# Another order of the steps behind each stage, a second bank for up products, and narrower stationary tiles, in a recurrence fused with two expert layers

**Trace summary.** One profiled execution on the slowest core, in us unless ns is written; L12 is line 12 of the kernel. 1 busy time (PEld: TensorE's weight loads), 2 busy tenths in 40 slices (PEclk: granted clock), 3 DMA queues, 4 the chain that ended last, 5 costly groups with the idle time before them and its releaser, 6 DMA issues.

```text
span 1318.1 us, 47002 instructions
## 1 busy us (share of the span) xinstructions
PE 1233.2 (94%) x21600; PEld 1073.2 (81%) x21600; DVE 507.5 (39%) x869; ACT 439.9 (33%) x1032; POOL 135.1 (10%) x145
## 2 busy tenths in 40 slices
PE   3768999999999999999999999999999999999998
PEld 3667888988978988887888888897898888888787
DVE  4655423523523433433343342352352343432010
ACT  2553333323333333332333323423323333333211
POOL 5452100001000100000010000000100010000000
PEclk9879999999999999999999999999999999999999
DMA  7245111112110211220211211211111021100000
GB/s 233 57 128 178 51 30 52 41 38 63 42 36 28 62 44 31 58 62 19 59 55 25 60 34 41 61 41 36 51 39 53 23 61 49 34 23 6 6 11 11
DMA packets 73876, 66.90 MB, mean 51 GB/s; under 512 B 47888, under 2 KB 56848, under 8 KB 73296
## 3 DMA queue, kind: packets, MB, share of 16 engines
q1 hardware_dynamic: 73680, 63.89, 16.8%
HBM read 56.00 MB, written 3.93 MB: 45 GB/s over the span
## 4 chain that ended last, share of the span: by engine, by line
PE 90%; DVE 6%; ACT 2%; issue 1%; POOL 1%; DMA 0%; SPq 0%; ACTq 0%; DVEq 0%; POOLq 0%
PE bank L536 26%; PE bank L416 19%; PE bank L581 16%; PE bank L556 8%; PE bank L565 7%; PE bank L432 4%; PE bank L439 3%; PE bank L455 2%; PE bank L484 2%; PE bank L500 2%; DVE t_b L742 1%; DVE nf L731 1%; PE bank L445 1%; DVE t_b L732 1%; DVE xt_b L734 1%
## 5 line engine op out<-in xcount | busy, mean ns | idle before, releaser
L581 PE MATMUL bank<-w_out,gt 128*128 128x320 f32 x768 | 233.9, 432 | 0.0
L739 DVE TENSOR_TENSOR t_b<-bank,level 128x512 bf16<-128x512 f32 x120 | 82.3, 686 | 264.2 <-PE bank L416 264.2
L581 PEld LDWEIGHTS bank<-w_out,gt 128*128 128x128 f32 x768 | 133.2, 189 | 34.4
L536 PE MATMUL bank<-x_hi,w_in_hi 128*128 128x256 f32 x576 | 127.9, 330 | 12.8 <-ACT gt L671 11.9
L671 ACT ACTIVATE gt<-bank 128x256 f32<-128x256 f32 x192 | 73.7, 384 | 197.6 <-PE bank L536 197.3
L795 DVE TENSOR_TENSOR h_t<-bank,h_t 128x256 f32<-128x256 f32 x144 | 61.1, 424 | 181.3 <-PE bank L536 180.7
L603 ACT ACTIVATE x_b<-bank 128x512 bf16<-128x512 f32 x120 | 71.0, 592 | 175.8 <-PE bank L416 175.8
L536 PEld LDWEIGHTS bank<-x_hi,w_in_hi 128*128 128x128 f32 x576 | 85.4, 188 | 36.1 <-ACT gt L671 21.4
L556 PE MATMUL bank<-x_t,w_exp 128*128 128x256 f32 x432 | 112.0, 395 | 0.9 <-ACT gt L603 0.9
L565 PE MATMUL bank<-h_t,w_mid 128*128 128x256 f32 x432 | 98.2, 382 | 0.7 <-DVE h_t L795 0.7
L536 PE MATMUL bank<-x_hi,w_in_lo 128*128 128x256 f32 x576 | 98.8, 279 | 0.0
(11 more groups left out here) (109 smaller groups left out, 1981.0 us busy)
## 6 DMA issues: line engine op xcount, KB each, us to landing
st<-bk SPq DMA_DIRECT2D x24, 512.0 KB, 3.9
dec<-wdec SPq DMA_DIRECT2D x24, 260.0 KB, 2.9
ak<-a_in SPq DMA_DIRECT2D x48, 128.0 KB, 3.9
v<-rv_in SPq DMA_DIRECT2D x24, 256.0 KB, 2.7
r<-rv_in SPq DMA_DIRECT2D x24, 256.0 KB, 2.8
tv<-vt_in SPq DMA_DIRECT2D x48, 80.0 KB, 2.6
vu<-vt_in SPq DMA_DIRECT2D x48, 80.0 KB, 2.7
out<-gt SPq DMA_DIRECT2D x24, 160.0 KB, 1.9
```

The costliest lines, as they stand in the source:

```text
L536: final = nc.tensor.matmul(o, w[:, k, m * PB:(m + 1) * PB], x[:, k, :], start=(i == 0), stop=(i == len(parts) - 1))
L581: final = nc.tensor.matmul(bank[P_DOWN[t]][:, 0:DM], gt[:, at:at + PB], w_out2[:, m, :], start=(m == 0), stop=(m == M2 - 1))
L739: nc.vector.tensor_tensor(t_b[:, :, :], pt(P_T), wide(level_mask[x]), ALU.mult).then_inc(e_t, 1)
```

**Starting point.**

- time, median of 3: 1318.42 us
- the profiled execution: 1319.83 us, span 1318.1 us
- TensorE matmul busy: 1233.2 us (94%)
- VectorE, ScalarE busy: 507.5 us, 439.9 us
- TensorE idle for named waits, 120 to 1230 us: 32.5 us
- TensorE busy in 400 to 600 us: 193.35 of 200 us
- PE, step ru of one g (L439, timeline, 30 of its 32): 1.04 us
- VectorE, scaling part 2 of one g (L720, two): 1.39 us
- VectorE, eviction of one level (L739): 0.68 us
- granted TensorE clock, mean: 0.991

**Computes.**

```
for t in range(S):                       # B,H,S,D = 4,8,768,40
    y[:, :, t] = einsum('bhd,bhde->bhe', r_t, state)
    Sa = einsum('bhde,bhe->bhd', state, a_t)
    state = state * w_t[:, :, None, :] - einsum('bhd,bhe->bhde', Sa, b_t) + einsum('bhd,bhe->bhde', v_t, k_t)
x = y.transpose(0, 2, 1, 3).reshape(3072, 320)
h = maximum(maximum(x @ w1, x @ w2), x @ w3)      # 320 -> 768
x2 = h @ w_out                                    # 768 -> 320
u = x2 @ w_in                                     # 320 -> 2048
out = (u * tanh(softplus(u))) @ w_out2            # 2048 -> 320
```

**Modification.** A list SLOT gives for each of the 16 stages what stands behind it, in that order. The portions move from stages 1, 3, 5, ... 15 to 0, 2, 5, 7, 9, 11, 13, 14; u moves from stage 2 to 1, s from 4 to 3, ru from 5 to 4, bt from 13 to 14, behind the portion, as does kt; the scaling stands behind the portion of its stage. VectorE makes t_b and xt_b before nf in stage n. Up product 1 of a unit writes bank 6. The stationary tiles of s and s0 have 40 columns instead of 64, and their results are read on 40 partitions of each half. VectorE's clearing moves behind stage n of the first step, r is loaded before v, and the weights' landing has three semaphores. The diff, cut to its core:

```diff
@@
         bank = [ctx.enter_context(nc.psum_tensor(f"bank{i}", [PB, 512], F32)) for i in range(8)]
         P_X, P_XT, P_T, P_C, P_D = range(5)
         P_E = (5, 6, 7)
-        P_UP, P_DOWN = 5, (6, 7)
+        P_DOWN = (6, 7)
+
+        def up_bank(m):
+            return 6 if m == 1 else 5
+
 
         def pt(i):
             return bank[i][:, :].rearrange("p (n c) -> p n c", n=NPP)
@@
             PREP += [("t", k), ("g", k)]
         for k in range(NN):
             PREP += [("r", k), ("c", k)]
-        CHAIN = {0: "z", 2: "u", 4: "s", 5: "ru", 6: "y"}
-        NEXT = {8: "s0", 10: "ak", 12: "rv", 13: "bt", 14: "kt"}
+
+
+        SLOT = ("z P", "u", "P", "s", "ru", "P", "y", "P", "s0", "P", "ak", "P", "rv", "P", "P bt kt", "")
+        CHAIN, NEXT = ("z", "u", "s", "ru", "y"), ("s0", "ak", "rv", "bt", "kt")
         SCALE = {9: 0, 10: 1, 11: 2, 12: 3}
-        FILLED = (0, 2, 4, 6, 8, 10, 11, 12, 13, 14, 15)
-
-
-        FILLED = (1, 3, 5, 7, 9, 11, 13, 15)
+        FILLED = [i for i, steps in enumerate(SLOT) if "P" in steps.split()]
 
         def parts(atoms, n):
             return [atoms[len(atoms) * i // n:len(atoms) * (i + 1) // n] for i in range(n)]
@@
             run("ready", 0, 0)
             for i, (kind, k) in enumerate(PREP):
                 run(kind, 0, k)
-                if i in NEXT and NEXT[i] != "s0":
-                    run(NEXT[i], 0, 0)
+                for step in SLOT[i].split():
+                    if step in NEXT and step != "s0":
+                        run(step, 0, 0)
                 if i in SCALE:
                     run("scale", 1, SCALE[i])
             for g in range(NS):
@@
                 for i, (kind, k) in enumerate(PREP):
                     if g + 1 < NS:
                         run(kind, g + 1, k)
-                    if i in CHAIN and not (CHAIN[i] == "s" and last(g)):
-                        run(CHAIN[i], g, 0)
-                    if i in CHAIN and CHAIN[i] == "s" and last(g) and g + 1 < NS:
-                        run("wipe", g, 0)
-                    if i in NEXT and g + 1 < NS and not (NEXT[i] == "s0" and last(g)):
-                        run(NEXT[i], g + 1, 0)
+                    if (g, i) == (2, 0):
+                        run("xs", 0, 0)
+                    for step in SLOT[i].split():
+                        if step in CHAIN and not (step == "s" and last(g)):
+                            run(step, g, 0)
+                        if step == "s" and last(g) and g + 1 < NS:
+                            run("wipe", g, 0)
+                        if step in NEXT and g + 1 < NS and not (step == "s0" and last(g)):
+                            run(step, g + 1, 0)
+                        if step == "P" and u >= 0:
+                            for kind_, m, j in PORTIONS[(g % 2) * len(FILLED) + FILLED.index(i)]:
+                                run(kind_, u + (kind_ == "xs"), (m, j))
                     if i in SCALE and g + 2 < NS:
                         run("scale", g + 2, SCALE[i])
-                    if u >= 0:
-                        if (g % 2, i, u) == (0, 0, 0):
-                            run("xs", 0, 0)
-                        for kind_, m, j in PORTIONS[(g % 2) * len(FILLED) + FILLED.index(i)] if i in FILLED else ():
-                            run(kind_, u + (kind_ == "xs"), (m, j))
-                    elif 1 <= i <= CUTS:
+                    if u < 0 and 1 <= i <= CUTS:
                         run("cut", 0, g * CUTS + i - 1)
                 if u >= 0 and g % 2:
                     run("store", u, 0)
@@
 
             load_dec(0)
             load_st(0)
+            load_r(0)
             load_v(0)
-            load_r(0)
             load_vt(0)
             load_st(1)
             load_raw(0)
@@
 
             STRAIGHT = [(pp, h) for pp in range(NPP) for h in range(2)]
 
-            def stacked(bk, sums, n, start="each"):
+            def stacked(bk, sums, n, start="each", out=HALF):
 
                 for pp, h in STRAIGHT:
                     fresh = start == "each" or (start == "first" and pp == 0)
-                    final = nc.tensor.matmul(pt(bk)[HALF[h], pp, 0:n], kb[:, h, pp, :], sums[:, h, pp, 0:n],
+                    m = out[h].stop - out[h].start
+                    final = nc.tensor.matmul(pt(bk)[out[h], pp, 0:n], kb[:, h, pp, 0:m], sums[:, h, pp, 0:n],
                                              start=fresh, stop=True, skip_group_check=start != "each")
                 return final
 
@@
                 if kind == "s0":
                     pe.wait_ge(t0_ok, ONE + g)
                     for pp, h in STRAIGHT:
-                        final = nc.tensor.matmul(pt(P_C)[HALF[h], pp, 0:D], tv[HALF[h], h, pp, :], eye[HALF[h], 0:D], start=True, stop=True)
+                        final = nc.tensor.matmul(pt(P_C)[USED[h], pp, 0:D], tv[HALF[h], h, pp, 0:D], eye[HALF[h], 0:D], start=True, stop=True)
                     final.then_inc(p_s0, 1)
 
             def chain(kind, g):
@@
                     pe.wait_ge(e_kt, ONE + g + 1)
                     pe.wait_ge(e_ak, ONE + g + 1)
                     pe.wait_ge(vt_landed, ONE + 64 * (g + 1))
+                    if g == 0:
+                        pe.wait_ge(s_zero, NZERO)
                     pe.wait_ge(t0_ok, ONE + g)
                     for pp, h in STRAIGHT:
                         final = nc.tensor.matmul(pt(P_C)[HALF[h], pp, 0:D], ak[g % 2][:, h, pp, :], tv[:, h, pp, 0:D], start=True, stop=True)
@@
                     crossed(P_C, xf, zt, D).then_inc(p_u, 1)
                 if kind == "s":
                     pe.wait_ge(e_u, ONE + 2 * g + 2)
-                    stacked(P_D, vu, D).then_inc(p_s, 1)
+                    stacked(P_D, vu, D, out=USED).then_inc(p_s, 1)
                 if kind == "ru":
                     pe.wait_ge(e_u, ONE + 2 * g + 2)
                     crossed(P_C, ut, r[g % 2], C).then_inc(p_ru, 1)
@@
                     final.then_inc(p1, 1)
                 if kind == "x2":
                     if (m, j) == (0, 0):
-                        pe.wait_ge(w_landed, ONE + 16 * 4)
+                        pe.wait_ge(wm_landed, ONE + 16 * 2)
                         pe.wait_ge(e1, ONE + u * M1 + M1)
                     for k in range(j * M1 // 2, (j + 1) * M1 // 2):
                         final = nc.tensor.matmul(bank[P_E[m]][:, 0:NT], w_mid[:, k, m * PB:(m + 1) * PB],
@@
                 if kind == "up":
                     if m == 0:
                         pe.wait_ge(e2, ONE + u * KT + KT)
-                    else:
-                        pe.wait_ge(m_g, ONE + u * M2 + m)
-                    in_halves(bank[P_UP][:, 0:NT], w_hi["w_in2"], w_lo["w_in2"], x2_hi, x2_lo, m).then_inc(p3, 1)
+                    elif m > 1:
+                        pe.wait_ge(m_g, ONE + u * M2 + (1 if m == 2 else m))
+                    in_halves(bank[up_bank(m)][:, 0:NT], w_hi["w_in2"], w_lo["w_in2"], x2_hi, x2_lo, m).then_inc(p3, 1)
                 if kind == "down":
                     if m == 0:
-                        pe.wait_ge(w_landed, ONE + 16 * 5)
+                        pe.wait_ge(wo_landed, ONE + 16)
+                        pe.wait_ge(m_g, ONE + u * M2 + 2)
                     pe.wait_ge(m_g, ONE + u * M2 + m + 1)
                     for t in range(TT):
                         at = m % GT * NT + t * PB
@@
                     final.then_inc(e_kt, 1)
                 if kind == "s0":
                     act.wait_ge(p_s0, ONE + ends(g))
-                    copy(s0[:, :, 0:D], pt(P_C)[:, :, 0:D]).then_inc(e_s0, 1)
+                    for rr in USED:
+                        final = copy(s0[rr, :, 0:D], pt(P_C)[rr, :, 0:D])
+                    final.then_inc(e_s0, 1)
                 if kind == "z":
                     act.wait_ge(p_z, ONE + g + 1)
                     copy(zt[:, :, 0:D], pt(P_C)[:, :, 0:D]).then_inc(e_z, 1)
@@
                     act.wait_ge(p3, ONE + u * M2 + m + 1)
                     act.wait_ge(p4, ONE + u * M2 + max(m + 1 - GT, 0))
                     act.wait_ge(stored, ONE + u * 16 * TT)
-                    nc.scalar.activation(gt[:, m % GT * NT:(m % GT + 1) * NT], bank[P_UP][:, 0:NT], ACT.Mish).then_inc(m_g, 1)
+                    nc.scalar.activation(gt[:, m % GT * NT:(m % GT + 1) * NT], bank[up_bank(m)][:, 0:NT], ACT.Mish).then_inc(m_g, 1)
                 if kind == "down" and m == M2 - 1:
                     act.wait_ge(p4, ONE + u * M2 + M2)
                     for t in range(TT):
@@
 
             def clear():
 
-                for t in (zt, s0):
-                    nc.vector.memset(t[:, :, D:C], 0.0)
+                nc.vector.memset(zt[:, :, D:C], 0.0)
+                nc.vector.memset(s0[:, :, :], 0.0)
                 for t in (kb, tv):
                     nc.vector.memset(t[:, :, :, D:C], 0.0)
                 for h, rr in enumerate(HALF):
@@
 
             def run(kind, g, x):
                 if kind == "ready":
+                    dve.wait_ge(s_const, NC_FIRST)
```

(24 more changed lines are left out.)

**Effect.** The kernel now needs 2.8% more time.

The changed kernel took 1357.08 us (1353.35 to 1359.39, 4 runs), the kernel before 1318.63 us beside it: 1.0282 times as long, 95% interval 1.0251 to 1.0313. The profiled execution took 1357.27 us with a span of 1355.5 us, 37.4 us over the span before.

The account below looks back on a forecast made before the run. TensorE was taken to bound the kernel: 1318.4 - 31 - 2 - 3 + 33 + 21 + 23 = 1359 us, shaded to 1356, 8 times in 10 between 1326 and 1372; slower 0.80.

Parts of the forecast that it names:

- TensorE bounds the kernel: From 120 to 1230 us TensorE is busy about 97%; only waits removed from or added to its stream count.
- Waits removed, 31 us: TensorE no longer waits at the seed (15.7 us), products 1 and 2 for the Mish (10.9), the last correction (4.3).
- The state's operations before level t 1, 33 us: VectorE does the state step's operations before that level's eviction: TensorE waits 1.5 us, 22 times, 33 us added.
- The transposed copies, 21 us: Before z, ScalarE's copies of bt and kt outlast TensorE's work: 0.8 to 1.2 us, 21 times, 21 us added.
- The scaling, 23 us: Scales behind the portion delay evictions of t 4 (about 1.4 us) and r 0 (0.7) in 11 even steps: 23 us.
- The 40-column tiles, 3 us: Narrower weights may shorten the 22 state products by a guessed 3 us; those of s0 expose a VectorE eviction.
- The start, 2 us gained: Product n no longer waits for the clearing, which moves behind it and delays the first level: some 2 us gained.
- The rival, that only a quarter of the 77 us of added waits shows: Products around delayed evictions cover more, so removed waits win: about 1303 us; faster by over 0.2% was given 0.16.
- The shading by 3 us, as queues rarely line up at their worst: The whole kernel's summed time of 1359 us was lowered to 1356, expecting queues seldom to meet at their worst.

**Why the prediction was right, and where it missed.**

The forecast was 1356 us (1326 to 1372) and slower with a chance of 0.80; measured were 1357.08 us, 1.0282 of the time before (1.0251 to 1.0313). The main cause is the order in the queues of VectorE and ScalarE. Three pieces of work came to stand between a TensorE product and the product that needs its result: the state's four operations before the eviction of level t 1, eight transposed copies with too little TensorE work before z, and the scaling behind a portion and so before two evictions. With all three places put right, and the rest of the change kept, the kernel took 1274.86 us instead of 1357.08. With the old order of steps, portions and scaling put back into the changed kernel it took 1290.10 us: the new order costs 67 us, and the rest of the change gains 29 us.

**TensorE bounds the kernel, so only its waits and its own work count: right.** The span grew by 37.4 us, which is 48.5 us more idle time and 11.1 us less busy time of TensorE. VectorE's busy time moved by 5 us of 508 and would explain nothing.

**Waits removed, 31 us: right.** The seed's waits for xt_b (15.7 us), those of up products for the Mish (10.9) and that for the correction's eviction behind kt (4.3) are gone but for 0.6 us. Yet part of the credit was misplaced. The step laid the seed's 15.7 us to the portion of expert work that now stands ahead of it; in the run with the old list in the changed kernel, and so no portion there, putting xt_b before nf in VectorE's queue alone left 3.8 us.

**The state's operations before level t 1, 33 us: right.** The forecast was 1.5 us in each of 22 steps. TensorE's waits for that level's eviction in the trace after are 1.60 us in 20 steps, 32.0 us, and 5.2 us in the two steps without portions. With VectorE's four operations put behind the eviction, and TensorE's order kept, the kernel took 1316.02 us, so 41 us were this place in the queue. The profiles have 32.8 us less idle time of TensorE for it (the 37.2 us of waits went, 3.8 us of others came in the two steps without portions) and 9.9 us less busy time, which the step had not counted.

The page "TensorE: Matmul & The Clock Gate" of the Trainium skill, section "Architectural detail: the array is 16× 32×32, not 1× 128×128", says that ScalarE and VectorE work their instructions in strict order. By that rule a level that is ready can't pass the state's pair. The trace agrees: t_b started at 457.89 us, right behind the pair's end, though its product had been ready for about 1.7 us.

**The transposed copies, 21 us: right.** The forecast was that z waits 0.8 to 1.2 us for ScalarE's copies of bt and kt in 21 steps; measured were 21.5 us in 21 waits, 1.16 us where they stand behind an output copy, 0.81 us where they don't and 1.8 us in the last step. With both transposes ahead of the portion the kernel took 1330.81 us.

**The scaling, 23 us: right mechanism, a little too much.** The scaling behind the portion was to delay the eviction of the last level (t 4) by 1.4 us, and the trace has 1.24 in 10 steps, 12.3 us; that of the first correction (r 0) by 0.7, and the trace has 0.59, 5.9 us. That is 18.2 us, in 10 even steps and not 11, as the last even step with first-layer products (g 22) has no step g + 2 to scale for. With the scaling ahead of the portion the kernel took 1333.68 us.

**The 40-column tiles, 3 us: the term was mis-sized.** The step gave them 3 us as a guess. TensorE's busy time in the two products fell by 13.8 us: s from 24.9 to 18.1, s0 from 24.3 to 17.3. For s0 the step foresaw that a VectorE eviction would show, and it does, as 3.7 us of new waits for a level, one behind each s0. The net is near 10 us, by these rows; no run changed the tiles alone. The groups of s, before and after (count, then busy us and mean ns):

```profile
L432 PE MATMUL bank<-vu,kb 128*64 128x40 f32 x704 | 24.9, 230 | 0.0
...
L439 PE MATMUL bank<-vu,kb 128*40 128x40 f32 x704 | 18.1, 209 | 0.1
```

The trace before held a hint. There the weight loads of 32 instructions with a 64-column tile took 1.01 us whether 40 columns were moved (s) or 64 (rv with kb), so the moving side didn't set the pace. With 40-column tiles they took 0.69 us. Two weight loads before and one after:

```profile
439.17 1.01 PEld L432 LDWEIGHTS bank<-vu,kb 128*64 128x64 f32 x32
446.43 1.01 PEld L432 LDWEIGHTS bank<-rvu,kb 128*64 128x64 f32 x32
...
454.98 0.69 PEld L439 LDWEIGHTS bank<-vu,kb 128*40 128x40 f32 x32
```

On this the Trainium skill, page "TensorE: Matmul & The Clock Gate", section "LDWEIGHTS (loading the stationary operand)", says that a weight load's time goes by the columns of the tile and not by its rows. The trace agrees: s (128 rows) and s0 (64 rows) both came to 0.69 us, 0.68 times as long with 0.625 times the columns.

**The start, 2 us gained: wrong.** The step was that the first product, n, no longer waits for VectorE's clearing of tiles. It began at 12.59 us instead of 13.10, though VectorE had ended its part for it at 9.82. The clearing then stood before the first level's eviction, which began at 20.13 us instead of 19.14: a loss of 1 us. What held n until 12.59 us stays open.

**The rival, that only a quarter of the 77 us of added waits shows: fell.** The three kinds of added waits are 37.2 + 21.5 + 18.2 = 76.9 us in the trace. (By the prediction's own terms the rival's time is about 1302 us and not 1303.)

**The shading by 3 us, as queues rarely line up at their worst: not borne out.** In the steps with portions each kind of wait had the same length, or the same two by turns, to 0.1 us; only the last wait for the copies was longer. Repeated steps in a fixed program order meet the same queue each time.

**That the total came within 2 us is in part luck.** The sum has 44 us more waits and 3 us less work of TensorE. The profiles have 48.5 us more idle time and 11.1 us less busy time: two misses, of 4.5 and 8 us, with opposite signs.

**What to carry to other kernels.**

Where engines keep program order, a schedule's list is also the order of every engine's queue. For each product that waits for an eviction, add up what the evicting engine has queued ahead of it and compare that with what TensorE does meanwhile: here this gave the length of the new waits in the steps with portions to about 0.2 us each. Put long work of VectorE and ScalarE just ahead of a long TensorE portion and behind the short eviction that the next product needs. Before a reordering is dropped because it is slower, look at which of its moves adds a wait: here the same list with three calls moved went from 1.0282 to 0.9655 of the time before.

**What the runs showed of the hardware.**

Short waits may cost some clock as well. In the kernel before, the granted clock was full from 120 us on. In the kernel after it fell to its lower level, 1.2 GHz, four times in that part, each time for a few microseconds. Windows of the kernel after (busy time and count of PE, PEld, DVE, ACT, POOL, then granted clock, DMA share, GB/s):

```profile
939.00:940.00 1.00, 0.00 (x0) 0.00 (x0) 0.96 (x2) 0.00 (x0) 0.00 (x0) 1.00 0.66 144
940.00:941.00 1.00, 0.73 (x33) 0.69 (x33) 0.96 (x3) 0.24 (x1) 0.00 (x0) 1.00 0.06 10
941.00:942.00 1.00, 1.00 (x9) 1.00 (x10) 0.64 (x1) 0.84 (x2) 0.00 (x0) 0.94 0.68 151
942.00:943.00 1.00, 1.00 (x3) 0.66 (x3) 0.00 (x0) 0.38 (x1) 0.00 (x0) 0.50 0.05 13
943.00:944.00 1.00, 1.00 (x4) 0.68 (x2) 0.00 (x0) 0.00 (x0) 0.00 (x0) 0.50 0.00 0
944.00:945.00 1.00, 1.00 (x6) 0.88 (x5) 0.00 (x0) 0.00 (x0) 0.00 (x0) 0.50 0.00 0
```

Before the fall TensorE had waited 1.60 us for t_b (it went on at 940.27 us). Between 130 us and the last 2 us the kernel after has three falls, that with the transposes put ahead one (at 714 us), that with the scaling put ahead two (at 346 and 1227 us), and each began less than 2 us after a wait of 1.60 or 1.77 us had ended. The kernel before, that with the state's operations behind the level, that with all three and that with the old list have no 1.60 us waits there and no fall. But most waits were followed by none: 17 of the 20 of 1.60 us in the kernel after, and those of 1.77 us in it and in the one with the state's operations behind the level. Waits of that length are thus the likely cause, which no run took by itself.

Taking 1 less the granted clock over stretches of 10 us and adding up (the last, incomplete stretch left out) gives 18.7 us after, 12.0 before and 11.9 with the state's operations put behind the level. TensorE was busy 1222.1 us for its 21600 instructions in the kernel after and 1212.2 us in the last of these, 9.9 us less; by the sums above the clock is likely 6.8 us of that. The clock of the start, full of waits in every run, moves by several microseconds too.
